# Three-stage fp32 kernel: last batch's row stores on SP's queue, and a wide product whose two sums end one behind the other

## The chip, the cores and the metric

One Trainium2 chip, one of its cores. The metric is the device time of one execution in microseconds (us), as the median of a few runs. The engines are TensorE (PE; its weight loads are shown as PEld), VectorE (DVE), ScalarE (ACT), GpSimd (POOL) and SyncE (SP), which here only issues DMAs. Each engine runs its own queue of instructions in order and meets the others at semaphores.

## What is computed

Three stages in float32, four batches of 768 rows of 384 values:

```python
# 1: linear attention with a decaying state, 8 heads of 48
state = alpha[:, :, t, :, None] * state + einsum('bhd,bhe->bhde', k[:, :, t], v[:, :, t])
y[:, :, t] = einsum('bhd,bhde->bhe', q[:, :, t], state)
# 2: four causal softmax attention experts of width 64, the top two of each row mixed
# 3: normalisation and two wide products (384 -> 1536 -> 384) with a residual
xn = (x - mu) / sqrt(var + 1e-06) * g_ln
out = x + maximum(xn @ w_ch1, 0.0) @ w_ch2
```

The change touches stage 3 alone.

## The kernel before

Each float32 operand of a product is held as two parts, HI and LO, and a product is three: HI x HI, LO x HI and HI x LO (`PARTS`).

A batch is six chunks of 128 rows. The loop `batches` (L332) runs the batches 0 to 2 as a loop body on every engine and writes batch 3 out behind it (`last` is true there). The order of the work within a body is written out by hand: `MIXTURE` is stage 2 and most of the normalisation, `woven` is stage 3, with stage 1 of the next batch laid between its steps. The last batch has no next one, so its second half is stage 3 almost alone.

Stage 3 takes two chunks at a time (256 rows), three such groups in a batch. A group has 12 steps (`FT`), 36 a batch, 144 in the kernel. Step m has two halves:

- "up" (L1053 to L1067): nine products of 256 columns into bank `B_UP[m % 2]`, a signal `up_done`. ScalarE takes the positive part (L607, `hid_hi`), VectorE the rest of it (L823, `hid_lo`), into one of three buffers `hid(m)`.
- "down" (L1068 to L1079): for each pair of parts and each of the two chunks t one product of 384 columns into bank 6 or 7 (`B_ACC[t]`), six in all, and one signal `down_done` behind the sixth. The banks gather the sums of the 12 steps of a group.

PE issues up m+3 behind down m. Behind the last step of a group VectorE waits for `down_done` and adds the two banks to the residual rows (L826 to L831), one chunk after the other, each with a signal `fin_done`. TensorE's first down of the next group waits for both, as its first product clears the bank. In every first group of a batch VectorE's list has a normalisation (L810) behind the two additions, which TensorE's transposes (L1048) wait for. ScalarE waits for `down_done` of step m-3 before it writes `hid(m)` (L604 to L607).

GpSimd's body (L505 to L518): six powers for the normalisation (L511), then for each chunk a wait for `fin_done` and a store of 128 rows to the output (L516, `out_dma`), then a wait for all six to land and a one-column addition with the signal `x1_free` (L517, L518), which lets the next batch write into the rows' buffer. In batch 3 nobody waits for that signal. SP's queue loads the inputs and copies q (`swap_q`, L377); its last instructions are the eight copies of batch 3.

The program's close, all that follows the engines' lists, is shown in the profile as line 205 (`with ExitStack() as ctx`).

Of the kernel before, what the change touches and what calls it, by code (L numbers as in the profile page):

```python
# [17 lines left out]
def build_program(nc, q, k, v, alpha, w_gate, wq, wk, wv, wo, g_ln, w_ch1, w_ch2, out):  # L18
# [6 lines left out]
    B, H, T, D = q.shape  # L25
    E, DM, HD = wq.shape
    F = w_ch1.shape[1]
    P = 128
    NC = T // P
# [55 lines left out]
    def chunk_at(w):  # L85

        return 2 * (NU - 1 - w // 2) + w % 2
# [4 lines left out]
    MLPT = NU * FT  # L92
# [3 lines left out]
    HR = 3  # L96
# [46 lines left out]
    for n in range(TILES):  # L143
# [12 lines left out]
        last = [("values", n // 2 - 1)] if n % 2 == 0 and n >= 2 else []  # L156
        if n >= 4 * E - 2:
            MIXTURE += last
            last = []
# [45 lines left out]
    with ExitStack() as ctx:  # L205
# [3 lines left out]
        def sem(name):  # L209
            return ctx.enter_context(nc.semaphore(name))  # L210
# [17 lines left out]
        with nc.sbuf_tensor("raw", [P, 8 * T], fp32) as raw:  # L228
            raw_q = raw[:, 0:768].rearrange("p (t c) -> p t c", t=KD)
            raw_k = raw[:, 768:1536].rearrange("p (t c) -> p t c", t=KD)  # L230
            raw_v = raw[:, 4 * T:4 * T + KD * VG].rearrange("p (t c) -> p t c", t=KD)
            raw_o = raw[:, 4000:4000 + EP * DM].rearrange("p (t c) -> p t c", t=EP)
# [8 lines left out]
        def hid(m):  # L241

            return qk_rows[:, 2 * KD:2 * KD + 2, (m % HR) * MT:(m % HR + 1) * MT]


        with nc.sbuf_tensor("x1_wide", [P, NC, E * 2 * HD], fp32) as x1_wide:
            x1 = x1_wide[:, :, 0:DM]
# [60 lines left out]
        def tiles(n):  # L308
            return psum[:, n, 0:KD * P].rearrange("p (k t) -> p k t", k=KD)

        names = """la0 la1 ld0 ld1 q_swapped ldv0 ldv1 ldv2 w1_in w2_in g_in out_dma x1_free pads_set consts_set raw_q raw_k raw_v raw_gate raw_o raw_scaled raw_hi raw_split
            w_scaled w_hi w_split aT_done qT_done kT_done prod_done scan_done end_done end_kept kq_done knT_done kn_done sc_done sc_masked
            upd_done state_sum state_done y_done xt_hi xt_lo
            proj_done proj_hi proj_lo gate_sub gate_exp gate_step
# [4 lines left out]
        s = {n: sem("s_" + n) for n in names}  # L319


        PARTS = [(HI, HI), (LO, HI), (HI, LO)]
# [15 lines left out]
        def load_v(eng, b, c):  # L338
            for odd, at, d0, d1 in VMOVES:
                eng.dma_start(ldv_pairs[:, c % LR, :, odd, at:at + d1 - d0],  # L340
                              v_pairs[b, odd, :, c * P:(c + 1) * P, d0:d1].rearrange("n p d -> p n d"))\
                    .then_inc(s[f"ldv{c % LR}"], 16)
# [20 lines left out]
        @block.sync  # L363
        def _(sp):
            def load_qka(b, c):
                for n, src in ((LA, alpha), (LQ, q), (LK, k)):
                    sp.dma_start(ld[:, c % LX, n, :, 0:D], src[b, :, c * P:(c + 1) * P, :].rearrange("h p d -> p h d"))\
                        .then_inc(s[f"{'la' if n == LA else 'ld'}{c % LX}"], 16)

            def swap_q(b):  # L370

                for x in range(EP):
                    sp.wait_ge(s["proj_lo"], b * PROJ + NG * (x + 1))
                    for a in range(2):
                        for half in range(2):
                            to, fr = slice(HD * half, HD * half + HD), slice(HD * (1 - half), HD * (2 - half))
                            sp.dma_start(q_swap[x][to, a, :].bitcast(fp32), qk[fr, 0, 2 * x + a, :].bitcast(fp32))\  # L377
                                .then_inc(s["q_swapped"], 16)

            def ahead(b, c, wraps, first=False):  # L380


                if wraps or c + LX < NC:
                    sp.wait_ge(s["kT_done"], b * NC + c + 1)
                    load_qka(b + (c + LX) // NC, (c + LX) % NC)
                if wraps or c + 2 < NC:
                    if c > 0:


                        if first:  # L390
                            sp.wait_ge(s["y_done"], c)
                        else:
                            sp.wait_ge(s["upd_done"], b * UPD + c)
                    load_v(sp, b + (c + 2) // NC, (c + 2) % NC)

            for c in range(LX):
                load_qka(0, c)
            for c in range(2):
                load_v(sp, 0, c)
            for c in range(NC):  # L400
                ahead(0, c, True, True)

            swap_q(0)
            with sp.Fori(1, B - 1) as b:
                for c in range(NC):
                    ahead(b, c, True)
                swap_q(b)
            for c in range(NC):
                ahead(B - 1, c, False)
            swap_q(B - 1)  # L410


        @block.gpsimd
        def _(pool):
# [4 lines left out]
            for r in range(LR):  # L419
                g.memset(ldv_pairs[:, r, :, 0, D:HP], 0.0)  # L420
                ins = g.memset(ldv_pairs[:, r, :, 1, QR:HP - DT], 0.0)
# [83 lines left out]
            def body(b, last):  # L505
                for w in range(NC):
                    pool.wait_ge(s["eps_done"], b * NC + w + 1)
                    r = w % 2
                    if w >= 2:
                        pool.wait_ge(s["xn_done"], b * NC + w - 1)  # L510
                    g.tensor_tensor(rstd[:, r:r + 1], veps[:, r:r + 1], minus_half[:, :], ALU.pow)\  # L511
                        .then_inc(s["rstd_done"], 1)
                for w in range(NC):
                    n = chunk_at(w)
                    pool.wait_ge(s["fin_done"], b * NC + w + 2)
                    pool.dma_start(out[b, n * P:(n + 1) * P, :], x1[:, n, :]).then_inc(s["out_dma"], 16)  # L516
                pool.wait_ge(s["out_dma"], (b + 1) * NC * 16)  # L517
                g.tensor_tensor(token[:, 1:2], zero[:, 0:1], zero[:, 0:1], ALU.add).then_inc(s["x1_free"], 1)  # L518

            batches(pool, body)  # L520


        @block.scalar
        def _(act):
# [77 lines left out]
            def mlp(step, m, b):  # L602
                if step == "up":
                    act.wait_ge(s["up_done"], b * MLPT + m + 1)  # L604
                    if m >= HR:
                        act.wait_ge(s["down_done"], b * MLPT + m - HR + 1)
                    a.activation(hid(m)[:, HI, :], bank(B_UP[m % 2], MT), ACT.Relu).then_inc(s["hid_hi"], 1)  # L607

            for step, c in LINEAR_ALONE:
# [28 lines left out]
        def _(dve):  # L638
# [180 lines left out]
            def mlp(step, m, b):  # L819
                if step == "up":  # L820
                    dve.wait_ge(s["hid_hi"], b * MLPT + m + 1)

                    vec.scalar_tensor_tensor(hid(m)[:, LO, :], bank(B_UP[m % 2], MT), 0.0,  # L823
                                             hid(m)[:, HI, :].bitcast(fp32), ALU.max, ALU.subtract)\
                        .then_inc(s["hid_lo"], 1)
                elif step == "down" and m % FT == FT - 1:  # L826
                    dve.wait_ge(s["down_done"], b * MLPT + m + 1)
                    for t in range(2):
                        n = chunk_at(2 * (m // FT) + t)
                        vec.tensor_tensor(x1[:, n, :], bank(B_ACC[t], DM), x1[:, n, :], ALU.add)\  # L830
                            .then_inc(s["fin_done"], 1)  # L831
# [21 lines left out]
        def _(pe):  # L853
# [197 lines left out]
            def mlp(step, m, b):  # L1051
                gi, f = m // FT, m % FT
                if step == "up":  # L1053
                    if m == 0:
                        pe.wait_ge(s["exp_done"], b * TILES + TILES)
                        pe.wait_ge(s["w_split"], W_1)
                    if f == 0:
                        pe.wait_ge(s["xnt_lo"], b * NC + 2 * (gi + 1))
                    if m >= 2:
                        pe.wait_ge(s["hid_lo"], b * MLPT + m - 1)  # L1060
                    c0 = chunk_at(2 * gi) * P
                    for kt in range(KD):
                        for wa, xa in PARTS:
                            ins = mm(bank(B_UP[m % 2], MT), w1[:, wa, kt, f * P:(f + 1) * P],  # L1064
                                     xnt[:, xa, kt, c0:c0 + MT],
                                     start=kt == 0 and wa == xa == HI, stop=kt == KD - 1 and xa == LO)
                    ins.then_inc(s["up_done"], 1)  # L1067
                elif step == "down":  # L1068
                    pe.wait_ge(s["hid_lo"], b * MLPT + m + 1)
                    if m == 0:  # L1070
                        pe.wait_ge(s["w_split"], len(PIECES))
                        pe.wait_ge(s["on_done"], b * UNITS + UNITS)
                    elif f == 0:
                        pe.wait_ge(s["fin_done"], b * NC + 2 * gi + 1)
                    for ha, wa in PARTS:
                        for t in range(2):
                            ins = mm(bank(B_ACC[t], DM), hid(m)[:, ha, t * P:(t + 1) * P], w2[:, wa, f, :],  # L1077
                                     start=f == 0 and ha == wa == HI, stop=f == FT - 1 and wa == LO)
                    ins.then_inc(s["down_done"], 1)  # L1079

            pe.wait_ge(s["pads_set"], 2)
            pe.wait_ge(s["consts_set"], 3)
# [39 lines left out]
```

## Time and profile before

| | |
|---|---|
| median of three runs | 808.18 us (805.88 to 809.56) |
| the profiled execution | 809.51 us, its span 806.4 us |
| busy in the span | PE 736.2 us, PEld 684.1, DVE 499.3, ACT 289.8, POOL 105.4 |
| L1077, the down products | 864, 179.6 us; mean 344 ns, pipelined |
| L1064, the up products | 1296, 184.3 us; mean 286 ns, pipelined |
| stores of rows (L516) | 24 of 192 KB, 2.2 us from issue to landing |
| copies to q_swap (L377) | 32 of 192 KB, 3.5 us |

Read it so: the span is the hardware profiler's stretch from the first to the last instruction. The products are pipelined, so a product's own time is longer than the distance between two; how long a row of products takes is read from the chain of work, which gives for each piece a start and the time to the next. A row's bracket says how long the engine was idle before it and who ended that.

### The profile page before, as it was taken

Reading aid. Unit: us, or ns where it says so; the run is one execution under the profiler, and the core shown is the slowest. Engines: PE = TensorE matmul, PEld = TensorE weight load, DVE = VectorE, ACT = ScalarE, POOL = GpSimd, SP = SyncE. Lnnn points to the kernel's source line nnn. Section 1 sums busy time; section 2 is a strip of 40 time slices with the busy share of each in tenths; the row PEclk is TensorE's granted clock in tenths of the full one; section 3 lists DMA queues with packets and bytes.
Section 4 is the critical chain, followed back from the end, with each engine's and each line's share of the span. In section 5 each row is a group of like instructions: output and inputs, shape, how many; then the busy total and the mean of one; then the engine's idle time right before and its main releaser. Section 6 shows DMA issues by size and latency. Waiting matters only on the chain.

```text
span 806.4 us, 17931 instructions
## 1 busy us (share of the span) xinstructions
PE 736.2 (91%) x6512; PEld 684.1 (85%) x6512; DVE 499.3 (62%) x1325; ACT 289.8 (36%) x749; POOL 105.4 (13%) x152
## 2 busy tenths in 40 slices
PE   6679888999998899999999889899999989999994
PEld 5568778998987888899989879799889988889994
DVE  6866996456673678546575478744675568844221
ACT  1135655221212476432211367622211247732110
POOL 6970760010000000000000000001000000000000
PEclk9999999999999999999999999999999999999998
DMA  9995000015543200003445300000532030000000
GB/s 142 169 290 109 1 2 1 2 33 67 87 53 63 80 1 2 1 2 59 71 70 80 102 2 2 2 2 20 79 61 41 21 80 1 2 1 1 20 20 20
DMA packets 119679, 37.46 MB, mean 46 GB/s; under 512 B 114896, under 2 KB 114912, under 8 KB 119584
## 3 DMA queue, kind: packets, MB, share of 16 engines
q1 hardware_dynamic: 115456, 25.18, 20.9%
q0 software_dynamic: 4128, 11.03, 4.3%
q8 instruction: 58, 0.95, 0.5%
q14 instruction: 37, 0.30, 0.1%
HBM read 25.17 MB, written 4.72 MB: 37 GB/s over the span
## 4 chain that ended last, share of the span: by engine, by line
PE 71%; DVE 12%; issue 6%; ACT 5%; DVEq 0%; POOL 0%; ACTq 0%; POOLq 0%
PE psum L1064 19%; PE psum L1077 18%; PE psum L957 6%; PE psum L1006 4%; PE psum L960 3%; PE psum L994 3%; DVE x_all L643 3%; PE psum L1037 3%; PE psum L896 3%; PE psum L912 2%; PE psum L876 2%; DVE nm L762 2%; ACT x_all L528 2%; PE psum L924 1%; PE psum L977 1%
## 5 line engine op out<-in xcount | busy, mean ns | idle before, releaser
L1064 PE MATMUL psum<-qk,w 128*128 128x256 f32 x1296 | 184.3, 286 | 0.0
L1077 PE MATMUL psum<-w,qk 128*128 128x384 f32 x864 | 179.6, 344 | 0.2
L1064 PEld LDWEIGHTS psum<-qk,w 128*128 128x128 f32 x1296 | 168.5, 188 | 3.3 <-issue 1.2
L823 DVE SCALAR_TENSOR_TENSOR qk<-psum,qk 128x256 fp32r<-128x256 f32 x144 | 60.9, 423 | 146.8 <-ACT qk L607 146.5
L1077 PEld LDWEIGHTS psum<-w,qk 128*128 128x128 f32 x864 | 145.0, 188 | 4.0 <-issue 2.9
L607 ACT ACTIVATE qk<-psum 128x256 fp32r<-128x256 f32 x144 | 55.3, 384 | 230.3 <-PE psum L1064 230.3
L643 DVE TENSOR_TENSOR x_all<-psum,x_all 128x512 fp32r<-128x512 f32 (+3 forms) x152 | 75.1, 507 | 19.2 <-ACT x_all L528 17.5
L528 ACT ACTIVATE x_all<-psum 128x512 fp32r<-128x512 f32 (+3 forms) x152 | 65.7, 455 | 48.8 <-PE psum L994 24.1
L643 DVE TENSOR_TENSOR qk<-psum,qk 64x384 fp32r<-64x384 f32 (+1 forms) x88 | 48.9, 556 | 43.6 <-ACT qk L528 42.5
L569 ACT ACTIVATE fs<-psum,nm 128x640 f32<-128x640 f32 (+2 forms) x96 | 61.0, 635 | 29.7 <-DVE nm L762 28.9
L994 PE MATMUL psum<-ident,fs 128*128 128x128 f32 x336 | 55.0, 281 | 12.3 <-DVE x_all L643 7.4
L762 DVE TENSOR_REDUCE nm<-psum 128x1 f32<-128x640 f32 (+2 forms) x96 | 59.3, 618 | 8.7 <-PE psum L982 8.5
L1006 PE MATMUL psum<-x_all,vh 128*128 128x256 f32 (+1 forms) x384 | 56.1, 290 | 7.9 <-DVE x_all L643 7.7
L1006 PEld LDWEIGHTS psum<-x_all,vh 128*128 128x128 f32 x384 | 50.6, 196 | 12.3 <-DVE x_all L643 12.3
L957 PE MATMUL psum<-x_all,wqk_s 128*128 128x384 f32 x288 | 53.5, 340 | 6.6 <-issue 5.4
L511 POOL TENSOR_TENSOR rstd<-veps,minus_half 128x1 f32<-128x1 f32 x24 | 13.3, 553 | 350.7 <-DVE veps L802 350.7
L528 ACT ACTIVATE qk<-psum 64x384 fp32r<-64x384 f32 (+1 forms) x88 | 42.9, 487 | 42.2 <-PE psum L957 35.7
L957 PEld LDWEIGHTS psum<-x_all,wqk_s 128*128 128x128 f32 x288 | 50.3, 188 | 7.8 <-issue 6.3
L977 PE MATMUL psum<-qk 128*128 128x512 f32 (+3 forms) x128 | 47.4, 370 | 7.5 <-ACT fs L569 4.4
L516 POOL DMA_DIRECT2D out_dram<-x_wide x24 | 13.3, 554 | 298.6 <-DVE x_wide L830 298.0
L994 PEld LDWEIGHTS psum<-ident,fs 128*128 128x128 f32 x336 | 36.4, 142 | 16.7 <-DVE x_all L643 7.8
L680 DVE TENSOR_TENSOR fs<-psum,causal 128x512 f32<-128x512 f32 x48 | 30.9, 685 | 27.2 <-PE psum L896 27.2
(122 smaller groups left out, 1019.7 us busy)
## 6 DMA issues: line engine op xcount, KB each, us to landing
q_swap<-qk SPq DMA_DIRECT2D x32, 192.0 KB, 3.5
ld<-in_alpha_dram SPq DMA_DIRECT2D x24, 192.0 KB, 3.2
ld<-in_q_dram SPq DMA_DIRECT2D x24, 192.0 KB, 4.0
ld<-in_k_dram SPq DMA_DIRECT2D x24, 192.0 KB, 4.6
w_in<-in_moe_w_ch_dram POOLq DMA_DIRECT2D x6, 768.0 KB, 10.3
out_dram<-x_wide POOLq DMA_DIRECT2D x24, 192.0 KB, 2.2
ldv<-in_v_dram SPq DMA_DIRECT2D x24, 96.0 KB, 4.3
ldv<-in_v_dram SPq DMA_DIRECT2D x24, 64.0 KB, 3.7
```

Of the source, the lines that this page charges most:

```text
L528: return a.activation(out, in_, ACT.Copy)
L569: a.activation(px[n % 2][:, 0:w], src, ACT.Exp, bias=nm[:, n:n + 1], scale=1.0, accum_out=rs[:, n:n + 1]).then_inc(s["exp_done"], 1)
L607: a.activation(hid(m)[:, HI, :], bank(B_UP[m % 2], MT), ACT.Relu).then_inc(s["hid_hi"], 1)
L643: return vec.tensor_tensor(out, in_, high.bitcast(fp32), ALU.subtract)
L762: vec.tensor_reduce(nm[:, n:n + 1], src, AX.X, ALU.max, negate=True).then_inc(s["max_done"], 1)
L823: vec.scalar_tensor_tensor(hid(m)[:, LO, :], bank(B_UP[m % 2], MT), 0.0, hid(m)[:, HI, :].bitcast(fp32), ALU.max, ALU.subtract)\
L957: ins = mm(bank(B_PROJ[n % 4], GT), wqk_s[:, w, wa, kt, x * P:(x + 1) * P], xt[:, xa, kt, tg * GT:(tg + 1) * GT], **flags)
L977: ins = mm(bk[:, 0:w], qk[:, 0, e, i * P:(i + 1) * P], qk[:, 1, e, c0:c0 + w], start=True, stop=False)
L994: ins = nc.tensor.transpose(quad(B_PT[x % 2])[:, j, :], px[n % 2][:, (j0 + j) * P:(j0 + j + 1) * P], ident[:, :])
L1006: ins = mm(psum[:, B_AV, lo_col:2 * P], vh[:, j, e, :, :].rearrange("p a d -> p (a d)"), probs_t[:, u % 2, a, j, lo_col:2 * P], start=j == ...
L1064: ins = mm(bank(B_UP[m % 2], MT), w1[:, wa, kt, f * P:(f + 1) * P], xnt[:, xa, kt, c0:c0 + MT], start=kt == 0 and wa == xa == HI, stop=kt ...
L1077: ins = mm(bank(B_ACC[t], DM), hid(m)[:, ha, t * P:(t + 1) * P], w2[:, wa, f, :], start=f == 0 and ha == wa == HI, stop=f == FT - 1 and wa ...
```

## The change

```diff
--- before.py
+++ after.py
@@ -308,7 +308,7 @@
         def tiles(n):
             return psum[:, n, 0:KD * P].rearrange("p (k t) -> p k t", k=KD)
 
-        names = """la0 la1 ld0 ld1 q_swapped ldv0 ldv1 ldv2 w1_in w2_in g_in out_dma x1_free pads_set consts_set raw_q raw_k raw_v raw_gate raw_o raw_scaled raw_hi raw_split
+        names = """la0 la1 ld0 ld1 q_swapped ldv0 ldv1 ldv2 w1_in w2_in g_in out_dma out_last x1_free pads_set consts_set raw_q raw_k raw_v raw_gate raw_o raw_scaled raw_hi raw_split
             w_scaled w_hi w_split aT_done qT_done kT_done prod_done scan_done end_done end_kept kq_done knT_done kn_done sc_done sc_masked
             upd_done state_sum state_done y_done xt_hi xt_lo
             proj_done proj_hi proj_lo gate_sub gate_exp gate_step
@@ -408,6 +408,12 @@
             for c in range(NC):
                 ahead(B - 1, c, False)
             swap_q(B - 1)
+
+            for w in range(NC):
+                n = chunk_at(w)
+                sp.wait_ge(s["fin_done"], (B - 1) * NC + w + 2)
+                sp.dma_start(out[B - 1, n * P:(n + 1) * P, :], x1[:, n, :]).then_inc(s["out_last"], 16)
+            sp.wait_ge(s["out_last"], NC * 16)
 
 
         @block.gpsimd
@@ -510,6 +516,8 @@
                         pool.wait_ge(s["xn_done"], b * NC + w - 1)
                     g.tensor_tensor(rstd[:, r:r + 1], veps[:, r:r + 1], minus_half[:, :], ALU.pow)\
                         .then_inc(s["rstd_done"], 1)
+                if last:
+                    return
                 for w in range(NC):
                     n = chunk_at(w)
                     pool.wait_ge(s["fin_done"], b * NC + w + 2)
@@ -603,7 +611,7 @@
                 if step == "up":
                     act.wait_ge(s["up_done"], b * MLPT + m + 1)
                     if m >= HR:
-                        act.wait_ge(s["down_done"], b * MLPT + m - HR + 1)
+                        act.wait_ge(s["down_done"], 2 * (b * MLPT + m - HR + 1))
                     a.activation(hid(m)[:, HI, :], bank(B_UP[m % 2], MT), ACT.Relu).then_inc(s["hid_hi"], 1)
 
             for step, c in LINEAR_ALONE:
@@ -824,8 +832,8 @@
                                              hid(m)[:, HI, :].bitcast(fp32), ALU.max, ALU.subtract)\
                         .then_inc(s["hid_lo"], 1)
                 elif step == "down" and m % FT == FT - 1:
-                    dve.wait_ge(s["down_done"], b * MLPT + m + 1)
                     for t in range(2):
+                        dve.wait_ge(s["down_done"], 2 * (b * MLPT + m) + t + 1)
                         n = chunk_at(2 * (m // FT) + t)
                         vec.tensor_tensor(x1[:, n, :], bank(B_ACC[t], DM), x1[:, n, :], ALU.add)\
                             .then_inc(s["fin_done"], 1)
@@ -1072,11 +1080,11 @@
                         pe.wait_ge(s["on_done"], b * UNITS + UNITS)
                     elif f == 0:
                         pe.wait_ge(s["fin_done"], b * NC + 2 * gi + 1)
-                    for ha, wa in PARTS:
-                        for t in range(2):
+                    for t in range(2):
+                        for ha, wa in PARTS:
                             ins = mm(bank(B_ACC[t], DM), hid(m)[:, ha, t * P:(t + 1) * P], w2[:, wa, f, :],
                                      start=f == 0 and ha == wa == HI, stop=f == FT - 1 and wa == LO)
-                    ins.then_inc(s["down_done"], 1)
+                        ins.then_inc(s["down_done"], 1)
 
             pe.wait_ge(s["pads_set"], 2)
             pe.wait_ge(s["consts_set"], 3)
```

In batch 3 GpSimd returns before its six stores; SP issues them in the same order behind `swap_q`, each behind the same `fin_done`, with a semaphore of its own, `out_last`, and waits for it at its end. The wait for landing and the token of batch 3 are gone from GpSimd. In every down step the products are ordered by chunk and then by parts, and each chunk's third product signals, so `down_done` goes up by two a step; VectorE waits for each chunk's sum by itself, and ScalarE's and VectorE's counts are doubled.

## Rows read from the trace of the kernel before

**Rows 1.** The page: the span, and each engine's busy time, share and instructions.

```profile
span 806.4 us, 17931 instructions
PE 736.2 (91%) x6512; PEld 684.1 (85%) x6512; DVE 499.3 (62%) x1325; ACT 289.8 (36%) x749; POOL 105.4 (13%) x152
```

**Rows 2.** The chain that ended last, 780 to 807: start us, us, what.

```profile
791.58 1.07 PE psum L1064 x9
792.65 3.19 PE psum L1077 x18
...
796.72 1.07 POOL out_dram L516 x2
...
799.56 0.23 POOLq L205
```

**Rows 3.** Line 205, the close: count, ns min/median/max, first and last start us.

```profile
L205 POOLq EVENT_SEMAPHORE  x2: 17/17/17, 806.2 to 806.3; - x2
L205 SPq DRAIN  x1: 383/383/383, 651.1 to 651.1; - x1
...
L205 POOLq DRAIN  x1: 6609/6609/6609, 799.6 to 799.6; - x1
```

**Rows 4.** Line 1110, the program's start, in the same form.

```profile
L1110 POOLq DRAIN  x1: 169/169/169, 0.5 to 0.5; - x1
```

**Rows 5.** Line 516, the stores, in the same form.

```profile
L516 POOL DMA_DIRECT2D out_dram<-x_wide x24: 539/539/672, 170.5 to 797.2; - x24
...
DMA to landing us min/median/max: 2.2/2.2/3.6
```

**Rows 6.** Timeline of GpSimd: start us, us, engine line op, [idle before <-releaser].

```profile
744.52 0.55 POOL L511 TENSOR_TENSOR rstd<-veps,minus_half 128x1 f32<-128x1 f32 x1 [5.54 <-DVE veps L802]
```

**Rows 7.** Timeline of all engines, 642 to 652.

```profile
643.68 1.13 DVE L643 TENSOR_TENSOR qk<-psum,qk 64x384 fp32r<-64x384 f32 x2 [0.47 <-ACT qk L528]
...
644.83 6.27 SPq L377 DMA_DIRECT2D q_swap<-qk  x8
```

**Rows 8.** Line 830, VectorE's additions of the sums.

```profile
L830 DVE TENSOR_TENSOR x_wide<-psum,x_wide x24: 545/552/558, 169.1 to 796.3; 128x384 f32<-128x384 f32 x24
```

**Rows 9.** Timeline of VectorE, 790 to 807.

```profile
795.87 1.02 DVE L830 TENSOR_TENSOR x_wide<-psum,x_wide 128x384 f32<-128x384 f32 x2 [2.34 <-PE psum L1077]
```

**Rows 10.** Line 377, SP's copies to q_swap.

```profile
DMA to landing us min/median/max: 2.7/3.5/4.9
```

**Rows 11.** The chain, 65 to 82 and 220 to 250.

```profile
69.65 3.20 PE psum L957 x18
...
223.59 0.44 PE psum L865 x4
...
229.81 0.87 PE psum L876 x8
```

**Rows 12.** Timeline of all engines, 744.8 to 749.

```profile
745.61 1.02 DVE L830 TENSOR_TENSOR x_wide<-psum,x_wide 128x384 f32<-128x384 f32 x2 [0.22 <-PE psum L1077]
...
747.07 0.55 PE L1048 MATMUL psum<-ident,fs 128*128 128x128 f32 x3 [0.43 <-DVE fs L810]
```

**Rows 13.** Line 810, who waited for it: us in total, times.

```profile
  PE psum L1048: 1.7, 4
```

**Rows 14.** Timeline of all engines, 764 to 776.

```profile
772.10 1.02 DVE L830 TENSOR_TENSOR x_wide<-psum,x_wide 128x384 f32<-128x384 f32 x2 [0.22 <-PE psum L1077]
...
773.24 0.99 PEld L1077 LDWEIGHTS psum<-w,qk 128*128 128x128 f32 x6 [0.31 <-issue]
```

**Rows 15.** Timeline of all engines, 210 to 213.5.

```profile
210.34 1.02 DVE L830 TENSOR_TENSOR x_wide<-psum,x_wide 128x384 f32<-128x384 f32 x2
...
211.75 1.08 PE L912 MATMUL psum<-fs,ldv 128*32 128x128 f32 x32
```

**Rows 16.** Timeline of all engines, 251 to 256.

```profile
253.82 1.65 PE L957 MATMUL psum<-x_all,wqk_s 128*128 128x384 f32 x8 [1.30 <-issue]
```

**Rows 17.** Busy us of PE, PEld, DVE, ACT, POOL, then PEclk, 747 to 794.

```profile
747.00:794.00 47.00, 46.80 (x327) 46.62 (x328) 10.93 (x26) 8.62 (x23) 1.74 (x4) 1.00 0.05 17
```

## The prediction

> **What bounds the kernel now.** I read the page's first rows, then the chain that ended last, then the last microseconds engine by engine. The page shows TensorE busy for 91% of the 806.4 us span, no other engine above 62% [rows 1]. The chain says the same for the wide products: a step of nine products at L1064 takes 1.07 us, the last three steps of six at L1077 take 3.19 us (1.06 each), and they follow each other without a gap [rows 2]. So the body moves only where TensorE stops, or where its products get longer or shorter. The end is another stage: the last products end at 795.84, and 10.6 us follow in which TensorE does nothing. The chain goes from a row addition on VectorE through two stores on GpSimd and a token, and its last piece, "POOLq L205", begins at 799.56 [rows 2]. Line 205 is where the program closes, and the rows of that line show what the page's busy shares leave out: GpSimd's queue has a DRAIN of 6609 ns from 799.6, and only after it, at 806.2, come the event semaphores that close the program. SyncE's DRAIN took 383 ns, at 651.1 [rows 3]. The reader should see that 6.6 of the last 10.6 us are one queue's DRAIN and stand behind the wait for the last store. At the start of the program the same queue's DRAIN took 169 ns [rows 4]; between the two GpSimd has issued DMAs of its own.
>
> **The stores, part by part.** Out of GpSimd's queue go six DMA issues of 0.54 us [rows 5], the wait for their landing, and the token's addition of 0.19 us. GpSimd's last work is then the power at 744.52, 0.55 us long [rows 6]. Its DRAIN can start near 745.1; at 6.61 us it ends at 751.7, under 44 us of products. Its cover is all that TensorE does after 751.7; if the cover were gone the price would again be 6.6 us.
>
> Into SP's queue go the same six issues. Nothing is queued there: the last eight copies for q_swap are issued from 644.83 on for 6.27 us [rows 7], and its DRAIN at 651.1 [rows 3] shows that the queue had come to the close of the program. The stores are moved past nothing on SP, and nobody waits behind them but the close. Four of the six belong to the first two group ends, whose additions are over by 773.12 [rows 14], and are hidden behind products up to 795.84, unless one lasted 20 us; only the last pair lies on the path.
>
> The last pair, step by step, on the clock of before:
>
> - The products run 18 in 3.19 us, 0.177 us each [rows 2]. In the new order the first tile's sum ends three products earlier, 0.53 us. VectorE is idle then (it was for 2.34 us ahead of 795.87 [rows 9]), so the first addition starts 0.53 us earlier, and the second, which waits for the last product, starts at 795.87 where the first did. One takes 552 ns [rows 8]; it ends at 796.42. The pair before ended at 796.89 (795.87 + 1.02), so 0.47 us are saved.
> - From the end of an addition to GpSimd's issue are 0.30 us (796.42 to 796.72). From VectorE's end to SP's issue I have one close row: low halves from 643.68 for 1.13 us, end 644.81, and SP's copy at 644.83, so 0.02 us [rows 7]. The issue starts at 796.44.
> - From issue to landing a store took 2.2 us from GpSimd's queue, issue included [rows 5]. No store goes out from SP's queue in this trace. Its nearest row is q_swap: the same 192 KB out of SBUF, 2.7 at least, 3.5 in the median, 4.9 at most [rows 10]; eight of these go out in 6.27 us [rows 7] and wait for each other, the stores come in twos, so I take the least, 2.7, and keep 2.2 and 4.9. The last rows have landed at 799.14.
> - SP wakes (0.02), and drains: between nothing and the 0.38 us of 651.1, which stood right behind a DMA's issue [rows 3, 7]. I take 0.2. From the end of GpSimd's DRAIN (806.2) to the end of the span are 0.2. Together 799.14 + 0.02 + 0.2 + 0.2 = 799.56, against 806.4. **The end gives 6.8 us**, from 4.4 (landing 4.9, drain 0.38) to 7.5 (landing 2.2, no drain).
>
> On the first byte the rows here show only whole landings, and by them SP's queue is the slower one. The Trainium skill (DMA: Bandwidth & Descriptors, Specifications) has the first byte at about 1 us from GpSimd's queue and about 0.6 us from SP's; by that the store would land in about 1.8 us and the end would give some 7.7 us, an estimate of that page which the trace of before can't show.
>
> **The order of the sums, part by part.** Each of the 144 steps at L1077 keeps its six products, with the same weights and columns. Three things change. First, three products in a row go to one bank where they took turns. The row to compare is L957, nine products of the same 384 columns into one bank: 18 took 3.20 us, against 3.19 for 18 at L1077 [rows 2, 11]. That is 0.5 ns a product, nothing that can be told. Second, a step signals twice. L876 signals behind its fourth and its eighth transpose and takes 0.87 us for eight; L865 signals once and takes 0.44 for four [rows 11]. So a signal in the middle costs under 0.01 us, and 144 of them under 1.4 us at the worst; I take nothing. Third, VectorE has a wait more at each of the twelve group ends. Queued behind it are the second addition and what follows, which before stood behind the later of the two signals anyway. ScalarE's threshold is doubled with the count, so it waits for the same step.
>
> Where does TensorE wait for the additions? There are three group ends in a batch.
>
> - First group end, four times. The transposes of L1048 start at 747.07 after 0.43 us of idle time that VectorE's L810 ends, and L810 is queued right behind the two additions, 745.61 to 746.63 [rows 12]. The list of who waited for L810 has four such places, 1.7 us together [rows 13]. New: the first sum is ready at 745.61 - 0.53 = 745.08, but VectorE is in L823 until 745.39 (its idle time ahead of 745.61 is 0.22), so the first addition starts at about 745.33 (additions follow each other with 0.08 us of overlap: two of 0.55 take 1.02), the second 0.47 later at 745.80, and it ends at 746.35 instead of 746.63. L810 and the transposes come 0.27 us earlier. What is late next is L810 itself. Four times 0.27 are 1.1 us.
> - Second group end. In the last batch the weight load of the next step comes at 773.24 after 0.31 us of idle time, right behind the additions' end at 773.12 [rows 14]; the profile calls it "issue", and I give it to the additions. With the same 0.22 us of idle time ahead of 772.10 they end 0.27 earlier, and 0.27 us are won. In the woven batches no idle time is shown on TensorE ahead of 211.75, where the first step after the additions of 210.34 starts [rows 15]: nothing.
> - Third group end. In the loop the next product starts at 253.82, after 1.30 us that no wait explains ("issue") [rows 16], and it doesn't use the additions: nothing. At 795.84 it is the end above.
>
> **These stalls give 1.35 us**, from 0 to 1.7 (the 1.7 us of L1048; a little more with the second end). The sum is 6.8 + 1.35 = 8.1 us. The profiled execution took 809.5 us, 3.1 outside its span, which I leave as it is; 801.4 in its terms. The median of the three runs is 808.18, 1.3 under the profiled one, so my forecast for the median is 808.2 - 8.1 = **800.1 us**. With both ends of each term the gain is 4.4 to 9.2 less up to 1.4 for the signals, and the three runs lie between -2.3 and +1.4 us of their median.
>
> **The rivals.**
>
> *The drain goes along with the stores.* The trace has one long DRAIN only, behind stores that had just landed, and can't tell whether it belongs to GpSimd's queue or to whoever issued last. If the close has to settle the transfers, SP would drain 6.6 us from 799.16: the span ends at 806.0, less 1.35 for the stalls, 804.6. That is 1.8 us under before: **806.4**, no change that a measurement tells. For it: nothing that SP had issued by 651.1 was a store. Against it: that DRAIN stood behind eight DMAs of SP's own, whose issues ended at 651.10 [rows 7] and of which the last had, by the least landing of 2.7 us, not landed [rows 10], and took 0.38 us. The Trainium skill (DMA: Bandwidth & Descriptors, Issuing engines are not separate DMA queues) says that DMAs of all issuing engines run on the same 16 DMA engines and that several issuers only save a sequencer's time; by that rule a store's landing alone changes nothing, and the gain can't come from the transfer, which in my sum it doesn't.
>
> *Only the end moves.* VectorE takes up the first sum no earlier because its new wait, or the L823 ahead of it, is in the way: stalls 0, the end 6.3 to 6.8 us, **801.7**. The profile speaks against it with the 0.22 us that VectorE was idle ahead of 745.61 and 772.10 [rows 12, 14].
>
> *Slower: the second signal or the shared bank costs TensorE time.* The place is the middle of each of the 144 steps at L1077, and the price is a bubble between the third and the fourth product. From 8.1 / 144 = 56 ns a step the gain is gone, from 84 ns the kernel is slower by 0.5%. At 90 ns (about the whole surplus of a step: 1.06 us for six against 0.96 for 2304 columns at one per cycle of the 2.4 GHz level, which a granted clock of 1.00 shows [rows 17]) it is 13.0 - 8.1: **813.1**. L876 and L957 speak against it [rows 11].
>
> **How the numbers follow.** The forecast has 0.82, the drain that goes along 0.10, only the end 0.05, the slower one 0.03. A measurement of this kernel tells about 0.5%, 4 us, from no change. Faster by more: the forecast and "only the end", 0.87, less 0.03 for runs that scatter by 2 us: 0.84. Within: 0.10 + 0.03 = 0.13. Slower: 0.03. The forecast's own range, with a gain of 4.4 to 9.2 and the scatter of the medians, is 797.5 to 804.5. To hold 8 in 10 over all cases it must take nearly all of that and some room for a sum that misses: 797.0 to 805.0.
>
> **What would show it.** In the profile after: GpSimd's DRAIN at line 205 starts near 745 and is long or short there, the last queue to drain is SP's, in under 0.4 us, and under 4.5 us lie between the last product and the end of the span. The first addition of the last pair starts about 0.5 us before the last product ends, the two are apart. Issue to landing on SP's stores: 2.2 to 3.5. L1048's wait on L810 is about 0.6 us in all instead of 1.7. 18 products at L1077 still take 3.2 us. It would be wrong if SP's DRAIN were of microseconds, if GpSimd's DRAIN ran on until the end, if a store from SP landed in over 5 us, or if the step at L1077 grew.

## The result and the profile after

The changed kernel takes 799.62 us (median of 10 runs, 797.13 to 805.45) against 806.93 for the one before (10 runs, 805.71 to 809.63). The ratio is 0.9913 with a 95% interval of 0.989 to 0.9936: 7.0 us faster, between 5.2 and 8.9. A second comparison of the same two kernels, on another occasion, gave 0.9911 (0.9893 to 0.9928). The forecast was 800.1. Ratios here leave out executions in a slower state: with the stores alone two of ten, 913.0 and 1011.8 us at granted clocks of 0.75 and 0.66, and one of the 33 beside them, 1394.5 us.

The profiled execution took 801.24 us, its span 799.5; lines 1064 and 1077 of before are now 1072 and 1085. The page's first rows:

```profile
span 799.5 us, 17949 instructions
PE 736.8 (92%) x6512; PEld 684.5 (86%) x6512; DVE 499.1 (62%) x1325; ACT 289.5 (36%) x749; POOL 102.0 (13%) x145
```

TensorE is as busy as in [rows 1]: 736.8 us against 736.2. What went was time in which TensorE stood. The chain of the changed kernel, 785 to 800 (start us, us, what), answers to [rows 2]:

```profile
787.06 1.05 PE psum L1085 x6
788.11 1.08 PE psum L1072 x9
...
793.46 2.62 PE psum L1085 x15
796.08 0.02 issue
796.11 1.08 DVE x_wide L838 x2
```

The chain leaves TensorE after 15 products of the last 18, since the first addition now waits for the first sum alone. The last three take another 0.53 us, to 796.61, and the span ends at 799.5: 2.9 us, where it was 10.6. Line 205 of the changed kernel, the close, answers to [rows 3]:

```profile
L205 POOLq EVENT_SEMAPHORE  x2: 17/17/17, 799.3 to 799.4; - x2
L205 POOLq DRAIN  x1: 6476/6476/6476, 745.8 to 745.8; - x1
...
L205 SPq COMPARE_BRANCH  x1: 38/38/38, 799.1 to 799.1; - x1
L205 SPq DRAIN  x1: 7/7/7, 799.3 to 799.3; - x1
```

GpSimd's DRAIN is about as long as before (6476 ns against 6609) but runs from 745.8 to 752.3, under products. SP's branch at 799.1 ends its wait for the landing, its DRAIN takes 7 ns, and the semaphores of the close follow at once. Line 415, the new stores, answers to [rows 5] and [rows 10]:

```profile
L415 SPq DMA_DIRECT2D out_dram<-x_wide x6: 332/338/367, 747.2 to 797.2; - x6
...
DMA to landing us min/median/max: 1.9/1.9/2.2
```

The timeline at the end and at the first and second group end of the last batch (start us, us, engine line op, in brackets the idle time before and who ended it) answers to [rows 9, 12, 14]:

```profile
746.33 0.42 DVE L831 SCALAR_TENSOR_TENSOR qk<-psum,qk 128x256 fp32r<-128x256 f32 x1 [0.54 <-ACT qk L615]
...
746.67 1.01 DVE L838 TENSOR_TENSOR x_wide<-psum,x_wide 128x384 f32<-128x384 f32 x2
746.77 1.24 PE L1072 MATMUL psum<-qk,w 128*128 128x256 f32 x9
...
748.12 0.31 PEld L1056 LDWEIGHTS psum<-ident,fs 128*128 128x128 f32 x3 [0.32 <-DVE fs L818]
...
772.86 1.01 DVE L838 TENSOR_TENSOR x_wide<-psum,x_wide 128x384 f32<-128x384 f32 x2
...
773.99 1.00 PEld L1085 LDWEIGHTS psum<-w,qk 128*128 128x128 f32 x6
...
796.11 1.08 DVE L838 TENSOR_TENSOR x_wide<-psum,x_wide 128x384 f32<-128x384 f32 x2 [1.77 <-PE psum L1085]
796.69 0.85 SPq L415 DMA_DIRECT2D out_dram<-x_wide  x2
```

At the first two group ends the additions carry no bracket: VectorE takes them up straight behind L831, and its 0.22 us of idle time are gone. At the second the next weight load has no idle time before it, where it had 0.31. At the first, TensorE still stops for L818 (L810 before), for less: the list of who waited for it has now

```profile
  PEld psum L1056: 1.6, 4
  PE psum L1056: 0.6, 3
```

against 1.7 us of PE in four places [rows 13].

### The profile page after: what moved, and what is told of

Read it like the earlier page. It is cut to its first block, busy times and chain, and to the rows that moved or that the text cites. A ratio compares the mean times of both kernels' runs of the same rounds, so it can differ in the third digit from the quotient of the medians.

```text
span 799.5 us, 17949 instructions
## 1 busy us (share of the span) xinstructions
PE 736.8 (92%) x6512; PEld 684.5 (86%) x6512; DVE 499.1 (62%) x1325; ACT 289.5 (36%) x749; POOL 102.0 (13%) x145
## 4 chain that ended last, share of the span: by engine, by line
PE 69%; DVE 14%; issue 6%; ACT 5%; DVEq 0%; ACTq 0%
PE psum L1072 18%; PE psum L1085 17%; PE psum L965 6%; PE psum L1014 4%; PE psum L968 3%; DVE x_all L651 3%; PE psum L1002 3%; PE psum L1045 3%; PE psum L904 2%; PE psum L920 2%; PE psum L884 2%; DVE nm L770 2%; ACT x_all L536 2%; PE psum L932 1%; DVE fs L660 1%
## 5 line engine op out<-in xcount | busy, mean ns | idle before, releaser
L831 DVE SCALAR_TENSOR_TENSOR qk<-psum,qk 128x256 fp32r<-128x256 f32 x144 | 61.0, 424 | 151.7 <-ACT qk L615 151.7
L524 POOL DMA_DIRECT2D out_dram<-x_wide x18 | 10.0, 553 | 247.3 <-DVE x_wide L838 246.7
```

## The experiments

Two questions: does the DRAIN belong to GpSimd's queue or to whoever stored last, and what is the order of the sums worth.

**The stores alone.**

```diff
 # SP, behind swap_q(B - 1); GpSimd returns before its stores in the last batch
+            for w in range(NC):
+                n = chunk_at(w)
+                sp.wait_ge(s["fin_done"], (B - 1) * NC + w + 2)
+                sp.dma_start(out[B - 1, n * P:(n + 1) * P, :], x1[:, n, :]).then_inc(s["out_last"], 16)
+            sp.wait_ge(s["out_last"], NC * 16)
```

> The stores of batch 3 on SP's queue, the wide product in its old order. If the end of the program is the cause (theory), the span loses GpSimd's DRAIN behind the stores (6.6 us before) and 0.3 us of a faster landing and wake-up, but keeps both additions behind the last product (0.5 us): 6.9 to 7.3 us less than before, ratio 0.991 to 0.992. L1048's stops stay at 1.7 us. If the order of the sums carries the gain (rival), this kernel is within 1 us of before, and the DRAIN has gone over to SP or to the time outside the span.

Measured: ratio 0.9898 (0.9866 to 0.9931), median 800.05 against 807.36. Its chain and its close:

```profile
789.47 3.19 PE psum L1085 x18
792.66 0.02 issue
792.68 0.56 DVE x_wide L838
```

```profile
L205 POOLq DRAIN  x1: 6472/6472/6472, 741.3 to 741.3; - x1
...
L205 SPq DRAIN  x1: 7/7/7, 795.8 to 795.8; - x1
```

The products end at 792.66, the span at 796.1: 3.4 us, 7.2 less than before and 0.5 more than with the new order, as the second addition again stands behind the first. TensorE's stops for L818 stay at 1.7 us in four places. The stores alone carry nearly the whole gain (7.2 of 7.7 us at the end); by time this kernel can't be told from the changed one.

**The order alone.** With the counts that ScalarE and VectorE wait for doubled, as in the change.

```diff
-                    for ha, wa in PARTS:
-                        for t in range(2):
+                    for t in range(2):
+                        for ha, wa in PARTS:
                             ins = mm(bank(B_ACC[t], DM), ...)
-                    ins.then_inc(s["down_done"], 1)
+                        ins.then_inc(s["down_done"], 1)
```

> The wide product in its new order, the stores of batch 3 on GpSimd's queue as before. Theory: a DRAIN of about 6.6 us stays between the last store and the end; the additions take 0.3 us off the stops at five group ends and 0.5 us at the end, 1.5 to 1.8 us in all, ratio 0.998, which a comparison can hardly tell from 1. 18 products at the down line still take 3.2 us. Rival (the shared bank or the second signal costs TensorE time): the steps grow, and 144 of them at 56 ns would make it 8 us slower, 814 to 815 us.

Measured: ratio 0.9976 (0.9948 to 1.0004), 806.64 us against 807.36. Its chain, and its close:

```profile
791.23 1.07 PE psum L1064 x9
792.31 2.66 PE psum L1077 x15
794.97 0.02 issue
794.99 0.57 DVE x_wide L830
795.56 0.28 issue
795.85 1.07 POOL out_dram L516 x2
```

```profile
L205 SPq DRAIN  x1: 383/383/383, 650.9 to 650.9; - x1
...
L205 POOLq DRAIN  x1: 6609/6609/6609, 798.7 to 798.7; - x1
```

Fifteen products in one bank at a time take 2.66 us, 0.177 each as before. Neither the bank nor the second signal costs TensorE's products anything: the rival on the slower side is out. (The doubled count does cost ScalarE something; see below, what the doubled count costs.) The DRAIN is back at the end with its 6609 ns to the nanosecond.

**GpSimd issues, SP waits.**

```diff
 # on the changed kernel: stores on GpSimd again
+                if last:
+                    return
                 pool.wait_ge(s["out_dma"], (b + 1) * NC * 16)
 # SP, at its end
+            sp.wait_ge(s["out_dma"], B * NC * 16)
```

> The new order; GpSimd issues the stores of batch 3, but SP waits for their landing, and GpSimd's queue ends right behind its last issue. If GpSimd's DRAIN has a length of its own that counts from its last instruction (theory), it starts when the last issue is over, about 1.8 us before the landing, and ends 6.5 us after: the span is 1.5 to 2.0 us shorter than with GpSimd waiting, still 5 us longer than with the stores on SP; ratio about 0.996. If the DRAIN is what waiting for a landing costs its queue (rival), SP's DRAIN gets long and GpSimd's short. If it only waits for transfers in flight, it ends with the landing, and the ratio is near 0.990.

Measured: ratio 0.9965 (0.9933 to 0.9998), 804.54 us.

```profile
792.51 1.07 POOL L517 DMA_DIRECT2D out_dram<-x_wide  x2 [22.12 <-DVE x_wide L833]
```

```profile
L205 POOLq DRAIN  x1: 6929/6929/6929, 793.0 to 793.0; - x1
L205 SPq COMPARE_BRANCH  x1: 38/38/38, 795.3 to 795.3; - x1
L205 SPq DRAIN  x1: 72/72/72, 795.8 to 795.8; - x1
```

The second issue ends at 793.58, the DRAIN at 799.93, 6.35 us later. The stores had landed by 795.3, when SP's wait was over, and SP's DRAIN took 0.07 us: GpSimd's DRAIN went on for 4.6 us with none of the stores left to land. So it doesn't wait for the transfers, and it doesn't go to the queue that waits for them.

**SP stores, GpSimd waits too.**

```diff
 # on the changed kernel
                 if last:
+                    pool.wait_ge(s["out_last"], NC * 16)
+                    g.tensor_tensor(token[:, 1:2], zero[:, 0:1], zero[:, 0:1], ALU.add).then_inc(s["x1_free"], 1)
                     return
```

> The changed kernel, but GpSimd too waits for the landing of SP's last stores and adds its token behind it. None of those stores is GpSimd's; its own last DMA lies some 150 us back. Theory: its DRAIN of about 6.5 us stands behind the token again, 6.6 to 6.9 us more than the changed kernel, about 806 us, ratio 0.999. Rival (the DRAIN settles stores just issued on the same queue): GpSimd's DRAIN is under 0.5 us here and the time stays within 0.5 us of the changed kernel, 800 us, ratio 0.991.

Measured: ratio 0.9965 (0.9933 to 0.9997), 805.18 us; I had put it nearer to 1.

```profile
L205 POOLq DRAIN  x1: 6117/6117/6117, 799.3 to 799.3; - x1
L205 SPq DRAIN  x1: 7/7/7, 799.5 to 799.5; - x1
```

With the stores on SP and none of GpSimd's own DMAs later than about 641 us, the DRAIN is still 6.1 us and stands at the end again, because GpSimd's queue comes to the close only behind the last landing. From the last product (796.8) to the end of the span (805.7) it is 8.9 us, 6.0 more than in the changed kernel, where I had expected 6.6 to 6.9. It is when that queue ends, not who stores, that made the gain.

**No DMA on GpSimd at all, GpSimd last.** All loads of weights and all stores go out from SP's queue, whose loop is written out for it (`load_weights`, `fetch_weights`, `store`).

```diff
 # SP
             for c in range(NC):
                 ahead(0, c, True, True)
+                if c == 0:
+                    load_weights()
+                elif c == 2:
+                    fetch_weights()
...
+                store(b - 1)
                 swap_q(b)
...
 # GpSimd
-                    pool.dma_start(out[b, n * P:(n + 1) * P, :], x1[:, n, :]).then_inc(s["out_dma"], 16)
                 pool.wait_ge(s["out_dma"], (b + 1) * NC * 16)
```

> The new order; every DMA of GpSimd's, weights and stores, goes out from SP's queue (its loop written out), and GpSimd still waits for the last landing and adds its token. GpSimd's DRAIN had 0.17 us at the program's start, ahead of any DMA of its own, and 6.1 to 6.9 us at the close in five kernels. Theory: the 6 us belong to a queue that has issued DMAs, so with none its DRAIN takes under 0.5 us and the span ends under 1 us behind the token. Rival: they belong to GpSimd at the close whatever it did, so the DRAIN is again over 6 us and stands in the path.

A single execution: 829.12 us, span 826.0.

```profile
825.54 0.19 POOL L529 TENSOR_TENSOR token<-zero 128x1 f32<-128x1 f32 x1 [52.71 <-DMA out_dram<-x_wide]
```

```profile
L205 POOLq DRAIN  x1: 301/301/301, 825.5 to 825.5; - x1
L205 SPq DRAIN  x1: 13/13/13, 825.7 to 825.7; - x1
```

GpSimd comes to the close behind the last landing, as before the change, and its DRAIN takes 0.30 us instead of 6.6. In these kernels the 6 us are there only where the queue has issued DMAs.

**The same, GpSimd not last.**

```diff
 # as above, and GpSimd's loop of batch 3 ends with its powers
+                if last:
+                    return
                 pool.wait_ge(s["out_dma"], (b + 1) * NC * 16)
```

> As the kernel before it in this list, but GpSimd ends with its last power. The end is that of the changed kernel whichever theory holds, 2.9 us behind the last product, so the time is that of the changed kernel plus or minus what SP's longer list does to the loads of the start: ratio 0.990 if nothing. If the weights, queued on SP ahead of later chunks' loads, hold these up, the first stage grows by some us (SP's issues of 37 weight loads at 0.5 us are 18 us of its queue) and the gain is gone: ratio 0.99 to 1.01.

Measured: ratio 1.0286 (1.0267 to 1.0305), 829.43 us, 23 us slower than the kernel before and 30 slower than the changed one beside it (799.61), which is what this edit was made on: a miss of my bounds. The end is short as expected (GpSimd's DRAIN 0.66 us at 770.0). The loss lies in the first stage, whose waits in the stretch 0 to 84 name it (who waited for whom: us, times, longest):

```profile
PE psum L878 <- DMA ld<-in_alpha_dram: 32.9, 2, 22.5
```

Twice TensorE stands for an input chunk, 32.9 us in all, whose load is queued on SP behind the weights' issues (46 ahead of the first of the two, from 15.2 to 39.6 us, and 52 in all, where I had counted 37). The first products of stage 2 start at 84.5 us, where they did at 58.5 in the changed kernel. The half microsecond an issue that I had put was right; the first stage had no room for them.

**The normalisation ahead of the additions.**

```diff
 # VectorE's list, on the changed kernel
+                order = woven(not last)
+                at, xn_at = order.index(("down", FT - 1)), order.index(("xn", NC - 1))
+                order.insert(at, order.pop(xn_at))
-                for step, n in woven(not last):
+                for step, n in order:
```

> The changed kernel with VectorE's normalisation put ahead of the two additions at the first group end of each batch. After the change TensorE still stopped 0.6 us in three of those four places for that normalisation. Theory: it now ends 0.9 us earlier and the transposes of line 1048 before never wait; the step behind them waits for the additions, which end about 0.4 us later, hardly at all: 0.3 to 0.9 us less than the changed kernel, ratio 0.990, too little for the timed runs, to be read from the idle time ahead of the transposes. Rival: the additions, now 0.4 us later, stop the next down step for as long as was won, and the stop only moves.

Measured: ratio 0.9906 (0.9883 to 0.993), median 799.2; the changed kernel beside it 0.9911, 799.61. The times don't tell the two apart, the timeline does:

```profile
746.34 0.47 DVE L818 TENSOR_SCALAR fs<-x_wide,stats,rstd 128x384 f32<-128x384 f32 x1
746.43 1.24 PE L1076 MATMUL psum<-qk,w 128*128 128x256 f32 x9
746.73 1.01 DVE L838 TENSOR_TENSOR x_wide<-psum,x_wide 128x384 f32<-128x384 f32 x2
...
747.51 0.49 PE L1060 MATMUL psum<-ident,fs 128*128 128x128 f32 x3
...
749.02 0.64 PE L1076 MATMUL psum<-qk,w 128*128 128x256 f32 x4
```

The transposes follow the up products without a stop. From one up step to the next (746.43 to 749.02) it is 2.59 us; in the changed kernel it was 2.79 (746.77 to 749.56). So 0.20 us are won here and, from the other three places in the same way (2.87 against 2.66), 0.8 us in all. The rival, that the stop only moves, is out, as the distance holds the next down step too. That the kernel as a whole is faster is not shown by the runs.

**The changed kernel again, and further profiles of three kernels.**

> The changed kernel unaltered, for comparison on the same chip with the three others: ratio 0.991 as before, span about 2.9 us behind the last product.

Measured: ratio 0.9911 (0.9893 to 0.9928), span 797.8, the close again 2.9 us behind the last product.

> The kernel before, a second profile. Its parts at the end and at the group ends lost 9.0 us between the two profiles, the runs only 7.2. The first products of stage 2 came at 56.5 us in the kernel before and at 58.1 to 59.0 in four kernels that hold the whole change, with 55.5 to 56.8 in three that hold a part. If that is a property of each program (theory), they come at 56 to 57 again here; if it is scatter of the crowded first loads (rival), anywhere from 55 to 59.

> The changed kernel, a third profile. By the theory of a property of the program the first products of stage 2 come at 58.5 us, plus or minus 0.3; by scatter anywhere from 55 to 59. The close is 2.9 us behind the last product again.

> The stores alone, a second profile. First products of stage 2 at 56.6 us plus or minus 0.3 if they belong to the program, anywhere from 55 to 59 if they scatter.

Start of the first product of stage 2's projections, the clock granted to TensorE up to it (as a share of full speed), start of the last down product, and the span, in us:

| kernel, execution | first projection | clock until then | last down product | span |
|---|---|---|---|---|
| before, 1 | 56.5 | 0.97 | 795.5 | 806.4 |
| before, 2 | 61.0 | 0.87 | 800.6 | 811.5 |
| changed, 1 | 58.5 | 0.94 | 796.3 | 799.5 |
| changed, again | 58.6 | 0.94 | 794.6 | 797.8 |
| changed, 3 | 56.6 | 0.97 | 799.4 | 802.7 |
| stores alone, 1 | 56.6 | 0.97 | 792.3 | 796.1 |
| stores alone, 2 | 58.4 | 0.94 | 796.7 | 800.4 |

The theory that each program has its own start is out: 56.5 and 61.0 in one kernel, 58.5 and 56.6 in the other. Nor is it scatter between 55 and 59, as 61.0 lies outside. The start goes with the granted clock ahead of it: the lower the clock, the later the start, whichever the kernel. From the last down product to the end of the span every execution agrees within its kernel: 10.9 us twice before, 3.2 three times changed, 3.8 twice with the stores alone.

## How the prediction held, point by point

- **GpSimd's DRAIN is hidden**: right. It starts at 745.8 (forecast: near 745.1), lasts 6.5 us, and its cover is 44 us of products. The rival, that the drain goes along with the stores, fell with SP's 7 ns and, apart from the change, with the kernels in which one queue issued and the other waited.
- **The end**, forecast 6.8 us (4.4 to 7.5): it was 10.6 - 2.9 = 7.7 us, above the range I had worked out. The term that was mis-sized is the landing from SP's queue, put at 2.7 by the copies to q_swap with 2.2 as the lower end; it took 1.9. The copies of q come eight in a row and are issued in 0.6 us each, the stores of two in 0.33. SP's DRAIN was 0.01 us, but the 0.2 that I had put for it were right in sum, as from SP's branch (799.1) to its DRAIN (799.3) it is 0.2. The wake-up, 0.03 us (VectorE's addition ended at 796.66, SP's issue began at 796.69), and the second addition half a microsecond earlier were as forecast. The estimate from the Trainium skill (DMA: Bandwidth & Descriptors, Specifications), 1.8 us by a first byte 0.4 us sooner, was nearer than my row: the trace has 1.9 against 2.2, 0.3 us. Of these 0.3 us 0.2 are the shorter issue, which the time to landing includes (0.33 against 0.54), so the trace doesn't show the first byte by itself. By the Trainium skill's rule on issuing engines (DMA: Bandwidth & Descriptors, Issuing engines are not separate DMA queues) the transfers themselves gain little, and the trace agrees: 0.3 us of 7.7.
- **The stops of TensorE**, forecast 1.35 us: from up step to up step across the first group end 3.10 us became 2.87 three times and 2.79 in the last batch; across the second in the last batch 2.49 became 2.19. That is 3 x 0.23 + 0.31 + 0.30 = 1.3 us, and "only the end moves" is out, though a clock could hardly tell it: the order alone has an interval that holds 1.
- **What the doubled count costs**, put at nothing: it takes back 0.5 of the 1.3 us. The prediction said of ScalarE's doubled threshold only that it waits for the same step. In batches 0 to 2 the batch number is a loop register, and there the doubled count brings another instruction on ScalarE, an ALU_OP. Line 606 of before is line 614 of the changed kernel:

```profile
L606 ACTq EVENT_SEMAPHORE  x132: 17/17/17, 140.6 to 791.6; - x132
```

```profile
L614 ACTq ALU_OP  x99: 38/38/38, 142.1 to 635.6; - x99
L614 ACTq EVENT_SEMAPHORE  x33: 17/17/17, 718.3 to 792.4; - x33
```

The 99 are the steps of batches 0 to 2 with that wait. In just these ScalarE starts on `hid_hi` 0.40 us behind the start of the last up product instead of 0.32, and VectorE follows it; in batch 3, and with the stores alone, it stays 0.32. TensorE then stands longer at two places in each of the three batches, for the transposes of L886 (now L894) and of L876 (now L884). Line 886 before, and line 894 changed, what their engine waited for (us, times):

```profile
  DVE fs L672: 0.6, 3
```

```profile
  DVE fs L680: 0.9, 3
```

At the other place 1.1 us became 1.3. So from down step 11 of batch 1 to its step 18 it is 22.91 us before and 22.85 changed: of the 0.23 us won at a group end of the loop 0.06 are left. The stops give 3 x 0.06 + 0.31 + 0.30 = 0.8 us and not 1.35; the 9.0 us in the expectation of the second profiles left this out.

- **The shared bank and the second signal cost TensorE nothing**: right, 18 or 15 products at 0.177 us.
- **The sum**, forecast 8.1 us. The parts in the trace make 7.7 + 0.8 = 8.5 us, and that the sum came near them is in part luck: the end was put 0.9 us too low and the stops 0.55 too high. The medians differ by 7.3 us; 8.5 lies within both comparisons (up to 8.9 and 8.6 us), so no part of the difference needs another cause, and none is excluded. That 800.1 lies within half a microsecond of the measured 799.6 is luck too: it was counted from a median of 808.2 us of three runs, where ten have 806.9, and from a gain of 8.1 instead of 7.3.
- **What the profiles differ by.** In the two profiled executions the spans differ by 6.9 us and the times by 8.3, since 3.1 us lay outside the span before and 1.7 after; I had left the 3.1 as it was. Between two executions of the changed kernel the stretch from the first projection to the last down product differs by 6.8 us (736.0 and 742.8). Here it is the clock: TensorE is busy for 695.0 us of the one and 701.8 of the other with the same number of products, at granted clocks of 1.00 and 0.99; it was at the lower of its two levels, 1.2 GHz, for none of the first stretch and for 17 us of the second. Single profiles therefore can't compare two kernels to a microsecond by their spans; the distances within one stage, at the same clock, can.

## What to carry to other kernels

Read the close of the program as a stage of its own: the busy shares leave it out, and here one row of it was 6.6 us of a path that no tuning of the products could touch. A queue with a long close should come to its end early; give its last duties to a queue whose close is short, and see that it doesn't wait for them either, not even for a token that nobody needs. But move only the last ones: the same queue's loads at the start, moved too, cost 30 us, as they stood ahead of loads that TensorE was waiting for. And when a signal is split in two, count what the new threshold costs the engines that wait for it inside a loop.

## What the runs showed of the hardware

- GpSimd's DRAIN at the close took 6.1 to 6.9 us in every kernel in which its queue had issued DMAs, whether the last of them was just issued or some 150 us past, and whether or not anything was left to land. Without a DMA of its own it took 0.30 and 0.66 us. What it does in the 6 us is not shown.
- Its record begins with the queue's last instruction and holds it (in the changed kernel the last power runs from 745.87 to 746.42 and the DRAIN from 745.83). From the end of that instruction the DRAIN goes on for 6.4 us with the last stores on GpSimd's queue, 5.9 with them on SP's, and under 0.1 without any DMA of GpSimd's.
- A wait whose count is worked out in the loop took ScalarE an ALU_OP of 38 ns in place of an EVENT_SEMAPHORE of 17 ns, and its next activation began 0.08 us later.
- A store of 128 rows of 1536 bytes needs 0.54 us of GpSimd's queue and lands in 2.2 us, and 0.33 us of SP's and lands in 1.9. From VectorE's signal to the issue it is 0.30 us on GpSimd and 0.03 on SP.
- Products of 384 columns follow each other in 0.177 us whether they take turns between two banks or stay in one, and a signal from the middle of a step adds nothing to that.
